# Slot-pair weights contracted in float32, with the pair products on VectorE and the left-over pairs in one batch

**Profiler page.** How to read it: one execution, slowest core, us unless ns; L and a number is a source line. 1 busy time by engine, 2 the same in 40 slices (tenths; PEclk the granted TensorE clock), 3 DMA queues, 4 the chain that set the end, 5 groups by cost and what they waited for, 6 DMA issues and landing times.

```text
span 307.5 us, 8073 instructions
## 1 busy us (share of the span) xinstructions
PE 267.3 (87%) x3288; PEld 211.3 (69%) x3288; DVE 199.6 (65%) x465; ACT 100.4 (33%) x163; POOL 96.5 (31%) x116
## 2 busy tenths in 40 slices
PE   0658898929998999998999999984979999999996
PEld 0556777718887888875694466663647678888885
DVE  6955587717785877893592255689999865353340
ACT  4675311201331332224420145482112334324321
POOL 8504353413353434643010043127876200000000
PEclk9999999968999999999999999997899999999999
DMA  7738766897699747208999998000000002121121
GB/s 269 296 99 276 191 187 175 275 333 207 183 362 269 222 130 214 81 4 330 416 426 406 423 449 354 22 0 0 2 0 0 1 2 85 66 85 65 66 85 64
DMA packets 20132, 54.73 MB, mean 178 GB/s; under 512 B 3744, under 2 KB 14144, under 8 KB 18432
## 3 DMA queue, kind: packets, MB, share of 16 engines
q1 hardware_dynamic: 20096, 54.23, 50.8%
HBM read 49.99 MB, written 4.23 MB: 176 GB/s over the span
## 4 chain that ended last, share of the span: by engine, by line
PE 69%; DVE 13%; DMA 6%; SPq 5%; issue 4%; ACT 3%; DVEq 0%; ACTq 0%
PE ps L953 60%; DMA attn<-kk 4%; PE ps L1167 3%; PE ps L1042 3%; DVE Zlr L898 3%; SPq L382 2%; DVE tlow L915 2%; SPq L388 1%; DVE wolr L354 1%; ACT Zhr L634 1%; DMA attn<-scratch_G 1%; ACT xTreg L556 1%; DMA scratch_G<-xTreg 1%; PE ps L1173 1%; DMA xTreg<-ig 1%
## 5 line engine op out<-in xcount | busy, mean ns | idle before, releaser
L953 PE MATMUL ps<-attn 128*64 128x96 f32 (+3 forms) x1968 | 94.0, 249 | 13.2 <-DMA attn<-kk 7.0
L953 PEld LDWEIGHTS ps<-attn 128*64 128x64 f32 (+1 forms) x1968 | 82.3, 137 | 26.1 <-issue 11.9
L493 POOL TENSOR_TENSOR attn<-attn 128x160 f32<-128x160 f32 x48 | 21.1, 461 | 70.9 <-issue 31.1
L730 DVE SCALAR_TENSOR_TENSOR attn<-attn,small,ps 128x41 f32<-128x41 f32 x176 | 30.8, 246 | 4.6 <-PE ps L953 4.6
L556 ACT COPY xTreg<-ps 80x512 f32<-80x512 f32 x24 | 13.5, 584 | 58.4 <-PE ps L1042 58.4
L953 PE MATMUL ps<-Whr,Phr 128*128 128x320 f32 x96 | 32.1, 334 | 0.0
L953 PE MATMUL ps<-Whr,Plr 128*128 128x320 f32 x96 | 29.7, 309 | 0.0
L953 PE MATMUL ps<-Wlr,Phr 128*128 128x320 f32 x96 | 29.6, 309 | 0.0
L713 DVE TENSOR_TENSOR attn<-ps,attn 128x512 f32<-128x512 f32 x24 | 16.5, 689 | 17.1 <-issue 11.1
L362 POOL TENSOR_TENSOR tlow<-freg 128x512 f32<-128x512 f32 x12 | 19.2, 1604 | 19.3 <-DVE freg L889 10.2
L923 DVE TENSOR_TENSOR Plr<-tail,Phr 128x512 fp32r<-128x512 f32 x20 | 13.8, 690 | 15.9 <-ACT Phr L640 15.9
(11 more groups left out here) (161 smaller groups left out, 453.2 us busy)
## 6 DMA issues: line engine op xcount, KB each, us to landing
attn<-kk SPq DMA_DIRECT2D x24, 416.0 KB, 4.5
front<-w SPq DMA_DIRECT2D x2, 2560.0 KB, 9.8
tail<-w SPq DMA_DIRECT2D x2, 2560.0 KB, 12.5
xTreg<-w SPq DMA_DIRECT2D x4, 1280.0 KB, 13.1
attn<-v SPq DMA_DIRECT2D x48, 82.0 KB, 3.4
xreg<-og SPq DMA_DIRECT2D x4, 960.0 KB, 6.9
attn<-qT SPq DMA_DIRECT2D x48, 80.0 KB
xreg<-w SPq DMA_DIRECT2D x3, 1280.0 KB, 11.3
```

The costliest lines, as they stand in the source:

```text
L493: last = g.tensor_tensor(ksb[n % 2][:, c, 0:HU * D].rearrange("r (h e) -> r h e", h=HU), knb[n % 3][:, c], last_col[:, c].unsqueeze(2).to_ ...
L730: last = v.scalar_tensor_tensor(out=C[:, cc + 1, p], in0=C[:, cc, p], scalar=dcy[:, 2 * u + p, cc:cc + 1], in1=pUv[:, p, c, 0:VW], op0=ALU ...
L953: return t_.matmul(o_, l_, r_, start=start, stop=stop)
```

**Timings so far.**

- time, median of 3 runs (lowest to highest): 308.96 us (307.82 to 309.29)
- span of the profiled execution: 307.5 us
- TensorE busy: 267.3 us, 87% of the span
- VectorE busy: 199.6 us, 65%
- ScalarE busy: 100.4 us, 33%
- GpSimd busy: 96.5 us, 31%
- mean granted TensorE clock: 0.976

**Computes.**

```python
x = (c @ slot_out)              # tokens x 32 slots, times 32 x 320
a = x @ w_a                     # 320 x 1536
b = x @ w_b
out = a * b @ w_out             # 1536 x 320
```

**Patch.**

`Zh`, `Zl` and the high and low parts of `w_out` are gone: TensorE multiplies `Zb` by `woreg` directly, both float32, four products of 128 x 128 by 128 x 320 for each block. VectorE does the second products too, in an order one block ahead of the sum. Shift 16 is left out of `Zb` (`NSH = 16`); its 32 columns are built for all 12 blocks at once by two products and one sum, and their 12 TensorE products run together behind block 1. The memory of the removed buffers is partly left empty.

```diff
-NSH = 17
+NSH = 16
@@ GpSimd
-            for i in range(NFT):
-                if i >= 2:
-                    pool.wait_ge(one["z_sb"], i - 1)
-                z2_op(g, i).then_inc(one["z2_sb"], 1)
-                if 1 <= i <= NFT // 2:
-                    w_out_low(pool, g, NFT // 2 + i - 1).then_inc(one["wol_g"], 1)
@@ ScalarE
-            w_out_high(0)
...
-            w_out_high(3)
-
-            for i in range(NFT):
-                act.wait_ge(one["z_sb"], i + 1)
-                if i >= 2:
-                    act.wait_ge(one["w2_mm"], i - 1)
-                s.copy(Zh[i % 2], Zb[i % 3].rearrange("r k s -> r (k s)")[:, 0:512]).then_inc(one["zh_sb"], 1)
@@ VectorE
-            for i in range(3):
-                w_out_low(v_, v, i).then_inc(one["wol_v"], 1)
...
-                if i == 0:
-                    for j in range(3, NFT // 2):
-                        w_out_low(v_, v, j).then_inc(one["wol_v"], 1)
-                if i == 2:
-                    last_rows(NT // 4 - 1)
-                if i >= 1:
-                    Z_low(i - 1)
...
+            def half_shift():
+                lo, hi = slice(0, 32), slice(16, 48)
+                v.tensor_tensor(Z16[0], ABd[:, 0, :, lo], ABd[:, 1, :, hi], ALU.mult).then_inc(one["z16_sb"], 1)
+                v.tensor_tensor(Z16[1], ABd[:, 0, :, hi], ABd[:, 1, :, lo], ALU.mult).then_inc(one["z16_sb"], 1)
+            def half_sum():
+                v_.wait_ge(one["z16_sb"], 2)
+                v.tensor_tensor(Z16[0], Z16[0], Z16[1], ALU.add).then_inc(one["z16_sum"], 1)
+            def products(i):
+                if i >= 3:
+                    v_.wait_ge(one["w2_mm"], i - 2)
+                z1_op(v, i).then_inc(one["z1_sb"], 1)
+                if i >= 2:
+                    v_.wait_ge(one["z_sb"], i - 1)
+                z2_op(v, i).then_inc(one["z2_sb"], 1)
+            def total(i):
+                v_.wait_ge(one["z1_sb"], i + 1)
+                v_.wait_ge(one["z2_sb"], i + 1)
+                v.tensor_tensor(Zb[i % 3][:, 1:NSH], Zb[i % 3][:, 1:NSH], Z2[i % 2][:, 1:NSH], ALU.add).then_inc(one["z_sb"], 1)
+            products(0)
+            for i in range(NFT):
+                if i + 1 < NFT:
+                    products(i + 1)
+                total(i)
+                if i == 0:
+                    half_shift()
+                if i == 1:
+                    half_sum()
+                if i == 2:
+                    last_rows(NT // 4 - 1)
@@ TensorE
+            def half_shift():
+                for q in range(4):
+                    pe.wait_ge(ld_wo[q], 16)
+                pe.wait_ge(one["z16_sum"], 1)
+                for r in range(3):
+                    for j in range(4):
+                        i = 3 * j + r
+                        mm(ps[6][32 * j:32 * j + 32, 0:DM], Z16[0][:, block_of(i)], woreg[:, DM * i:DM * (i + 1)], start=(r == 0), stop=(r == 2))
             for i in range(NFT):
...
-                mm(ps[6][32 * (i // 3):32 * (i // 3) + 32, 0:DM], zf[:, 512:544], woreg[:, cols], start=(i % 3 == 0), stop=(i % 3 == 2))
...
                 for k in range(4):
-                    zc = slice(128 * k, 128 * k + 128)
-                    mm(ps[k][:, 0:DM], Zh[i % 2][:, zc], wohr[:, cols], start=(i == 0), stop=False)
-                    mm(ps[k][:, 0:DM], Zh[i % 2][:, zc], wolr[:, cols], start=False, stop=False)
-                    last = mm(ps[k][:, 0:DM], Zl[i % 2][:, zc], wohr[:, cols], start=False, stop=(i == NFT - 1))
+                    last = mm(ps[k][:, 0:DM], zf[:, 128 * k:128 * k + 128], woreg[:, cols], start=(i == 0), stop=(i == NFT - 1))
...
+                if i == 1:
+                    half_shift()
```

More of the change, by code:

```diff
@@ L132, in build @@
         TL = 5 * ZW + 2048 + 768
-        wohr, wolr = sbuf("wohr", NFT * DM, F32R), sbuf("wolr", NFT * DM, F32R)
+        sbuf("xhole", XC)
         tlow, woreg = sbuf("tlow", TL), sbuf("woreg", NFT * DM)
-        Zhr, Zlr = sbuf("Zhr", 1024, F32R), sbuf("Zlr", 1024, F32R)
+        z16reg = sbuf("z16reg", 2048)
         sbuf("rest", XT - TL - NFT * DM - 2048)
@@ L242, in build @@
         Z2 = [zreg[:, (3 + i) * ZW:(4 + i) * ZW].rearrange("r (k s) -> r k s", s=32) for i in range(2)]
-        Zh = [Zhr[:, 512 * i:512 * i + 512] for i in range(2)]
-        Zl = [Zlr[:, 512 * i:512 * i + 512] for i in range(2)]
+        Z16 = [z16reg[:, NFT * 32 * i:NFT * 32 * (i + 1)].rearrange("r (f s) -> r f s", f=NFT) for i in range(2)]
         Ph = [Phr[:, i * 512:(i + 1) * 512] for i in range(3)]
@@ L285, in build @@
             "q16", "q_sb", "q_ps", "q4_sb", "p_sb", "o2_ps", "o2_sb", "so_ps", "so_sb", "ab_ps", "ab_sb", "abT_ps",
-            "abd_a", "abd_v", "z1_sb", "zh_sb", "zl_sb", "woh_sb", "wol_v", "wol_g", "z2_sb", "z_sb", "w2_mm", "w_bank", "wh_sb", "wl_sb", "w4_ev", "w4_ps", "w4h_sb", "w4_sb", "ph_sb", "pl_sb",
+            "abd_a", "abd_v", "z1_sb", "z2_sb", "z_sb", "z16_sb", "z16_sum", "w2_mm", "w_bank", "wh_sb", "wl_sb", "w4_ev", "w4_ps", "w4h_sb", "w4_sb", "ph_sb", "pl_sb",
             "o_ps", "oa_sb", "ov_sb", "consts_done", "scale_sb")}
@@ L348, in dt_ps, with z1_op @@
             return [ps[6], ps[7], ps[2]][i][:].rearrange("r (c b n) -> r c b n", c=4, b=B)
[L350 to L354, removed]
         def block_of(i):
             return i // 3 + 4 * (i % 3)
+        def z1_op(eng, i):
+            return eng.tensor_tensor(Zb[i % 3], fixed(ABd[:, 0, block_of(i)], NSH), shifted(ABd[:, 1, block_of(i)], 0, NSH),
+                                     ALU.mult)
         def z2_op(eng, i):
@@ L521, in _ @@
                 pair_products(pool, g, t).then_inc(one["pair_g"], 1)
-            pool.wait_ge(one["abd_a"], 2)
-            pool.wait_ge(one["abd_v"], 2)
-            for i in range(NFT):
-                if i >= 2:
-                    pool.wait_ge(one["z_sb"], i - 1)
-                z2_op(g, i).then_inc(one["z2_sb"], 1)
-                if 1 <= i <= NFT // 2:
-                    w_out_low(pool, g, NFT // 2 + i - 1).then_inc(one["wol_g"], 1)
         @block.scalar
@@ L598, in tiles @@
                     s.copy(Pm[t], job_ps(t + t // 4)[:]).then_inc(one["p_sb"], 1)
[L600 to L605, removed]
             relu(0)
@@ L616, in _ @@
             tiles(T1, T3)
-            w_out_high(0)
             act.wait_ge(one["ab_ps"], 1)
             s.copy(absb[:, 0], ps[1][:, 0:384]).then_inc(one["ab_a"], 1)
-            w_out_high(1)
             tiles(T3, T4)
@@ L625, in _ @@
                 s.copy(ABd[:, 0, :, 32 * half:32 * half + 32], ps[2][:, 0:384].rearrange("r (f s) -> r f s", f=NFT)).then_inc(one["abd_a"], 1)
-            w_out_high(2)
             tiles(T4, NT)
-            w_out_high(3)
-            for i in range(NFT):
-                act.wait_ge(one["z_sb"], i + 1)
-                if i >= 2:
-                    act.wait_ge(one["w2_mm"], i - 1)
-                s.copy(Zh[i % 2], Zb[i % 3].rearrange("r k s -> r (k s)")[:, 0:512]).then_inc(one["zh_sb"], 1)
             def high(t):
@@ L891, in _ @@
             v_.wait_ge(one["abd_a"], 2)
[L893 to L901, removed]
+            def half_shift():
[6 more added lines that the diff above has]
+            def products(i):
                 if i >= 3:
                     v_.wait_ge(one["w2_mm"], i - 2)
-                v.tensor_tensor(Zb[i % 3], fixed(ABd[:, 0, block_of(i)], NSH), shifted(ABd[:, 1, block_of(i)], 0, NSH),
-                                ALU.mult).then_inc(one["z1_sb"], 1)
-                if i == 0:
-                    for j in range(3, NFT // 2):
-                        w_out_low(v_, v, j).then_inc(one["wol_v"], 1)
-                if i == 2:
-                    last_rows(NT // 4 - 1)
-                if i >= 1:
-                    Z_low(i - 1)
+                z1_op(v, i).then_inc(one["z1_sb"], 1)
[3 more added lines that the diff above has]
+            def total(i):
                 v_.wait_ge(one["z1_sb"], i + 1)
@@ L915, in _ @@
                 v.tensor_tensor(Zb[i % 3][:, 1:NSH], Zb[i % 3][:, 1:NSH], Z2[i % 2][:, 1:NSH], ALU.add).then_inc(one["z_sb"], 1)
-            Z_low(NFT - 1)
+            products(0)
[9 more added lines that the diff above has]
+                    last_rows(NT // 4 - 1)
             def low(t):
```

**Forecast.** Waits alternating between TensorE and operand preparation bound the stage; 208.85 + 26.4 + 1.6 + 2.5 + 0.5 ends it at 239.9 us, not 249.0, 9.1 us off 308.96, about 299.8. Forecast 299.6 us, between 296.5 and 303.5 us.

**After the run.** Change in run time: -3.9%.

| | before | after |
|---|---|---|
| time, median (lowest to highest) | 309.12 us (307.82 to 309.44) | 297.76 us (296.39 to 298.82) |
| ratio of the times, 95% interval | | 0.9608 (0.9569 to 0.9647) |
| span of the profiled execution (its own time) | 307.5 us | 295.7 us (297.45 us) |
| TensorE busy, share of the span | 267.3 us, 87% | 264.1 us, 89% |
| VectorE busy | 199.6 us, 65% | 183.1 us, 62% |

The account below looks back on a forecast made before the run.

Parts of the forecast that it names:

- the sum behind it: Whole kernel: the stage ends at 239.9 us instead of 249.0 us, 9.1 us off 308.96, so about 299.8 us.
- the stage: Where twelve blocks of slot pairs become the combined weights, 210.7 to 249.0 us before; predicted to end at 239.9 us.
- VectorE's three operations: VectorE's work per block after the change: three operations of 0.65 to 0.71 us, about 2.0 us.
- The size of a float32 product: TensorE's four float32 products of 320 columns per block: estimated at 0.55 us each, 2.2 us a block.
- Twelve blocks at that price: TensorE's float32 products for all twelve blocks: counted at 26.4 us.
- The strongest way to the other side: Float32 products as two passes, weight loads not hidden, 0.91 us each: 17 us longer, kernel 317 us; slower given 0.05.
- The batch: TensorE's left-over products, run together: counted at about 1.6 us.
- The start: First sum ahead of TensorE's products: five operations directly after 205.5 us, ending near 208.85 us instead of coming at 210.0 us.
- The clock: Granted clock of 0.50 after TensorE's idle time: most of it expected again, some 2.5 us lost.
- The 0.5 us put down for waits: Waits: 0.5 us added in the sum for the stage's end.
- the output stage: Stage behind the combined weights: 55.0 us at full clock, predicted untouched.

**Why the prediction was right.**

The forecast was 299.6 us, and the sum behind it, 299.8 us, took 9.1 us off the time before; measured were 297.76 us, 11.4 us less. The account below goes by the profiled executions, in which the span fell by 11.8 us.

**What bounded the stage.** The prediction said that TensorE's work in the stage alternated with the preparation of its operands. That was so. In the kernel before a block took 2.84 us where GpSimd made only its second product (VectorE's sums at 238.94 and 241.78 us) and some 3.5 us where it also made a weight part, while TensorE's own work was 2.61 us, as one of the last blocks shows, in which it didn't wait. Its narrow loads and those of the next block, in the trace of the kernel before:

```profile
243.93 0.14 PEld L953 LDWEIGHTS ps<-woreg,tlow 128*32 128x32 f32 x2 [0.19 <-issue]
...
246.54 0.14 PEld L953 LDWEIGHTS ps<-woreg,tlow 128*32 128x32 f32 x2 [0.19 <-issue]
```

After the change the prediction counted 2.0 us a block for VectorE's three operations and 2.2 us for TensorE, which made TensorE the limit. So it was: TensorE doesn't wait from its first product on, a block takes it 2.154 us, and VectorE 1.83 us.

**The main cause.** The kernel is faster because two things come together. Without the split nothing but five short operations stands ahead of the first product, and the stage's limit passes from VectorE and GpSimd to TensorE; and TensorE's own time for a block is 2.15 us only because the narrow products of the left-over pairs are out of it. Either one without the other is worth little: with float32 products but not the other two parts the kernel took 308.33 us (0.4% less than before), with all of the change but the batch 306.69 us, with all of it but float32 306.13 us, and with the three parts together 297.76 us. Batching is worth 8.9 us on top of the rest, dropping the split 8.4 us on top of the rest. Most of the latter is the making of the weights' high and low parts: made again with nobody reading them, they cost 6.7 us. Moving the second products off GpSimd is worth 1.0 us, which isn't clear of noise: with them put back the kernel took 298.81 us.

**The size of a float32 product.** The estimate was 0.55 us from narrow products and a short-float one; measured were 0.5385 us. Twelve blocks at that price are 25.8 us, not 26.4 us. The strongest way to the other side, weight loads that aren't hidden and 0.91 us a product, didn't come true: the loads, 0.19 us each, ran during the products. The Trainium skill, page FP8 and Floating Point Precision, section "TensorE Precision Notes", gives true float32 four passes through the array; 320 columns four times at 2.4 GHz are 0.533 us, an estimate from that page, and the trace agrees with 0.5385 us.

**The batch.** It was counted at 1.6 us and took 1.75 us. What the prediction left out is what it replaces: it gave no worth to taking the narrow products out of the blocks. That had no effect on the sum, which was built up from the new work, but it left unsaid that the result hangs on the batch as much as on float32: without it the kernel took 306.69 us. The trace of the kernel before already showed the price: of the 2.61 us of a block, twelve wide products 0.147 us apart are 1.76 us, so the narrow one costs 0.85 us, and between float32 products it cost 0.86 us.

**The start.** The prediction put the first sum's end at 208.85 us in the trace before; that is 5.63 us behind the copy that marks the stage's beginning. Measured were 5.30 us to TensorE's first product, right behind that sum. The five operations, 0.65 to 0.69 us long, start 0.57 to 0.61 us apart, so the durations overstate the chain. The weight parts were rightly named as what held up the start: made again with nobody reading them, they delayed TensorE by 5.2 us and cost 6.7 us. There they weigh more than in the kernel before, where GpSimd made its own spread over the blocks.

**The clock.** Counted were 2.5 us lost at the lower clock. Before, TensorE was idle but for two short records from 207.0 to 213.0 us, and the granted clock was 0.50 from 211 to 217 us. After, it was idle for 2.4 us, and the windows of one microsecond show 0.78, 0.50, 0.50 and 0.51 from 208 to 212 us and 1.00 from there on: 1.7 us lost. This term was too large by 0.8 us, the largest single error of the sum, and idle time alone doesn't settle it: with the second products back on GpSimd TensorE was idle for 3.1 us and the granted clock stayed at 1.00. That a loss of the forecast's order came is in part luck. The 0.5 us put down for waits were about 0.2 us.

**The remainder.** These terms make up 1.8 us of the difference; 0.9 us more come from ahead of the stage. There the kernel before makes some of the weight parts, but over all kernels the start of the stage doesn't follow them, so what made these 0.9 us stays open. Against that the output stage took 0.2 us more of the span than before.

**What to carry to other kernels.**

Price work by the engine that will be the limit after the change, not by the one that is it now. Batching the narrow products gave 8.9 us with float32, where TensorE stayed the limit, and 3.2 us with the split kept and the second products on VectorE (309.36 and 306.13 us): there it took TensorE below its 2.61 us a block, but VectorE's 2.34 us stepped in. Here narrow products were cheap together, on four column strips, and dear one by one between the wide ones of each block. And look at what stands ahead of the first product of a stage: preparation that "is only done once" delays the whole stage, and here it had TensorE start at the lower clock as well.

**What the runs showed of the hardware.**

- A narrow product (32 columns of weights, 320 moving, float32) between wide float32 ones takes 0.86 us of TensorE, more than a wide one (0.54 us); between the split's short ones it took 0.85 us of a block's 2.61 us. Twelve in one go, on the array's four column strips in turn, took 1.75 us.
- With GpSimd out of the way the split isn't slower by pace: behind the first main product the stage took 28.9 us with it (VectorE the limit, 2.34 us a block) and 29.5 us with float32 (TensorE, 2.15 us, and 1.75 us for the batch).
- In the kernel after, TensorE had been idle for 2.4 us and worked again from 207.61 us on, and the granted clock was 0.50 from 209 to 212 us. With the weight parts made again it had been idle for 6.7 us, and the clock was 0.50 from 210 to 219 us, 4.8 us of them with TensorE at work. With the second products back on GpSimd it had been idle for 3.1 us, and the clock was 1.00 throughout: the longer idle time didn't lower it there.
- Two-input operations of VectorE on float32 took 1.3 to 1.7 us while GpSimd ran its own, and 0.65 to 0.73 us when it didn't. Without GpSimd they start 0.57 to 0.61 us apart, less than they last.
